# The second layer's norms as pairs of fp32r matmuls, and one scaling of x moved six steps

**Profiler page.** How to read it: one execution, slowest core, us unless ns; L and a number is a source line. 1 busy time by engine, 2 the same in 40 slices (tenths; PEclk the granted TensorE clock), 3 DMA queues, 4 the chain that set the end, 5 groups by cost and what they waited for, 6 DMA issues and landing times.

```text
span 970.8 us, 23913 instructions
## 1 busy us (share of the span) xinstructions
PE 949.8 (98%) x9426; PEld 789.3 (81%) x9426; DVE 666.2 (69%) x1074; ACT 404.6 (42%) x853; POOL 550.3 (57%) x441
## 2 busy tenths in 40 slices
PE   6989999999999999999999999999999999999998
PEld 4989988888888888888888888778888778888887
DVE  6887667576857756675425967788677799577670
ACT  5544333234333433433343545445633346344423
POOL 7798866566666666466242406688516788211134
PEclk9999999999999999999999999999999999999999
DMA  7654443435434343533242436443154341344201
GB/s 263 243 164 139 142 140 113 162 125 175 176 125 152 135 152 102 191 134 114 84 158 60 174 138 215 141 163 108 48 213 175 130 163 55 103 179 163 82 1 66
DMA packets 51360, 135.12 MB, mean 139 GB/s; under 512 B 7409, under 2 KB 10929, under 8 KB 51249
## 3 DMA queue, kind: packets, MB, share of 16 engines
q1 hardware_dynamic: 51248, 133.58, 39.7%
HBM read 107.30 MB, written 25.17 MB: 136 GB/s over the span
## 4 chain that ended last, share of the span: by engine, by line
PE 82%; POOL 7%; issue 5%; DVE 3%; DMA 1%; ACT 1%; SPq 0%; DVEq 0%; POOLq 0%; ACTq 0%
PE ps_down L954 8%; PE ps_down L955 7%; PE ps_down L956 7%; PE ps_val L954 6%; PE ps_val L955 6%; PE ps_val L956 6%; PE ps_gate L954 6%; PE ps_gate L955 6%; PE ps_gate L956 6%; PE ps_level L1063 4%; PE ps_level L1268 3%; PE ps_level L1270 3%; PE ps_level L1269 3%; PE ps_val L1268 1%; PE ps_val L1270 1%
## 5 line engine op out<-in xcount | busy, mean ns | idle before, releaser
L2068 POOL TENSOR_TENSOR h_lo<-h_raw,h_hi 128x512 fp32r<-128x512 f32 (+1 forms) x84 | 112.3, 1338 | 208.1 <-ACT h_hi L1380 199.3
L954 PE MATMUL ps_down<-h_hi,down_hi 128*128 128x512 f32 (+1 forms) x360 | 135.4, 376 | 0.8 <-POOL h_lo L2068 0.8
L955 PE MATMUL ps_down<-h_hi,down_lo 128*128 128x512 f32 (+1 forms) x360 | 132.6, 368 | 0.0
L956 PE MATMUL ps_down<-h_lo,down_hi 128*128 128x512 f32 (+1 forms) x360 | 132.6, 368 | 0.0
L1667 DVE TENSOR_TENSOR h_raw<-h_raw,ps_val 128x512 f32<-128x512 f32 (+1 forms) x84 | 51.1, 608 | 90.7 <-PE ps_val L956 88.6
L1380 ACT ACTIVATE h_hi<-h_raw 128x512 fp32r<-128x512 f32 (+1 forms) x84 | 48.0, 571 | 139.9 <-DVE h_raw L1667 139.9
L954 PE MATMUL ps_gate<-x_hi,up_weights 128*128 128x512 f32 (+1 forms) x252 | 94.5, 375 | 0.0
L954 PE MATMUL ps_val<-x_hi,up_weights 128*128 128x512 f32 (+1 forms) x249 | 90.4, 363 | 1.7 <-ACT y_last L1426 1.7
L955 PE MATMUL ps_gate<-x_hi,up_weights 128*128 128x512 f32 (+1 forms) x252 | 91.6, 363 | 0.0
L956 PE MATMUL ps_gate<-x_lo,up_weights 128*128 128x512 f32 (+1 forms) x252 | 91.6, 363 | 0.0
L955 PE MATMUL ps_val<-x_hi,up_weights 128*128 128x512 f32 (+1 forms) x249 | 90.1, 362 | 0.0
(11 more groups left out here) (296 smaller groups left out, 2366.2 us busy)
## 6 DMA issues: line engine op xcount, KB each, us to landing
ring<-sums_dram SPq DMA_DIRECT2D x72, 640.0 KB, 4.9
r_block<-in_r_blk_dram SPq DMA_DIRECT2D x22, 768.0 KB, 4.9
chunk_in<-in_a_t_dram SPq DMA_DIRECT2D x24, 512.0 KB, 3.7
chunk_in<-in_a_n_dram SPq DMA_DIRECT2D x22, 384.0 KB, 4.5
sums_dram<-sum_lo SPq DMA_DIRECT2D x24, 320.0 KB, 3.0
staging<-in_weights_dram SPq DMA_DIRECT2D x18, 384.0 KB, 4.0
raw<-in_blocks_dram SPq DMA_DIRECT2D x8, 576.0 KB, 5.9
sums_dram<-sum_hi SPq DMA_DIRECT2D x12, 320.0 KB, 2.4
```

What stands on the lines that cost most here:

```text
L954: nc.tensor.matmul(dst, w_hi, x_h, start=first, stop=False)
L955: nc.tensor.matmul(dst, w_lo, x_h, start=False, stop=False)
L956: return nc.tensor.matmul(dst, w_hi, x_l, start=False, stop=last)
L2068: nc.gpsimd.tensor_tensor(h_lo[:, f % 3, 0:WIDTH[t]], h_raw[:, f % 2, 0:WIDTH[t]], h_hi[:, f % 3, 0:WIDTH[t]].bitcast(F32), ALU.subtract). ...
```

**Old kernel.**

- time, median of 3 runs: 974.12 us (974.12 to 974.64)
- profiled execution: 972.65 us, span 970.8 us
- TensorE matmul busy: 949.8 us (98%)
- VectorE / ScalarE / GpSimd busy: 666.2 (69%) / 404.6 (42%) / 550.3 us (57%)
- chain that ended last: PE 82%, POOL 7%, issue 5%, DVE 3%

**Task.**

```python
def reference(**kwargs):
    ...
    x = np.ascontiguousarray(attn_out.transpose(0, 2, 1, 3)).reshape(B * S, H * D)   # 3072 x 384
    x = _moe_ref(x=x, **moe_kwargs)
    return _moe2_ref(x=x, **moe2_kwargs)

def _moe_ref(x, w_gate, w_val, w_out):            # 384 -> 1536 -> 384
    g = x @ w_gate
    silu = g * (1.0 / (1.0 + np.exp(-g)))
    val = x @ w_val
    return (silu * val @ w_out).astype(np.float32)

def _moe2_ref(x, w_gate, w_val, w_out, rms_g):
    rms = np.sqrt(np.mean(x * x, axis=-1, keepdims=True) + 1e-06)
    xn = x / rms * rms_g
    g = xn @ w_gate
    silu = g * (1.0 / (1.0 + np.exp(-g)))
    val = xn @ w_val
    return (silu * val @ w_out).astype(np.float32)
```

**Change tried.** The sum of squares is split into a high part, rounded on ScalarE, and a low part, subtracted on GpSimd; two fp32r matmuls with ones add into one bank in place of one fp32 matmul. In the first layer's last tile the norms and their inverses come one slot later. In a round, the additions for the second tile come one split of h earlier, its norm one step later, and the scaling of its x at step 12 in place of step 6 of the last triple.

```diff
-NORM_AT = (8, 9)
-INVERSE_AT = (12, 12)
+NORM_AT = (9, 10)
+INVERSE_AT = (13, 13)
 NORM_X_AT = (16, 17)
...
 SQUARE_STEP = (((0, 22), (0, 24), (0, 27)), ((2, 4), (2, 5), (2, 10)))
-NORM_STEP = ((1, 5), (2, 14))
-NORM_X = ((2, 0), (3, 6))
+SPLIT_SQUARES = ((0, 28), (2, 11))
+NORM_STEP = ((1, 5), (2, 15))
+NORM_X = ((2, 0), (3, 12))
...
-        ones = over("ones", [P, P], F32, "pow_nat")
+        ones = over("ones", [P, P], F32R, "pow_nat")
+        squares_hi = over("squares_hi", [P, TOK], F32R, "chunk_in", (2 * FREED + 1) * TOK)
+        squares_lo = over("squares_lo", [P, TOK], F32R, "chunk_in", 2 * FREED * TOK)
+        squares_hi1 = over("squares_hi1", [P, TOK], F32R, "chunk_in", (FREED - 1) * TOK)
+        squares_lo1 = over("squares_lo1", [P, TOK], F32R, "chunk_in", (FREED - 2) * TOK)
...
-                nc.tensor.matmul(place, ones[:, :], norm_of(k)[0], start=True, stop=True).then_inc(norm_summed, 1)
+                pe.wait_ge(squares_lo_done, k + 1)
+                hi, lo = squares_of(k)
+                nc.tensor.matmul(place, ones[:, :], hi, start=True, stop=False, skip_group_check=True)
+                nc.tensor.matmul(place, ones[:, :], lo, start=False, stop=True, skip_group_check=True)\
+                  .then_inc(norm_summed, 1)
...
+            def split_squares(k):
+
+                act.wait_ge(sq_added[k % 2], k // 2 * 2 + 2)
+                nc.scalar.activation(squares_of(k)[0], norm_of(k)[0], ACT.Copy).then_inc(squares_hi_done, 1)
...
+            def low_squares(k):
+                pool.wait_ge(squares_hi_done, k + 1)
+                hi, lo = squares_of(k)
+                nc.gpsimd.tensor_tensor(lo, norm_of(k)[0], hi.bitcast(F32), ALU.subtract)\
+                  .then_inc(squares_lo_done, 1)
...
                         for n in range(2):
-                            if r + 1 < ROUNDS and SQUARE_STEP[n][0][0] == q and n and i:
-                                add_squares(2 * r + 2 + n, i)
+                            if r + 1 < ROUNDS and SQUARE_STEP[n][0][0] == q and n and i < 2:
+                                add_squares(2 * r + 2 + n, i + 1)
+                                if i:
+                                    low_squares(2 * r + 2 + n)
```

More of the change, by code:

```diff
@@ L537, in turned, with squares_of @@
             return half_mean[:, k * 12:k * 12 + 12].rearrange("p (x j) -> p x j", x=3)
-        ones = over("ones", [P, P], F32, "pow_nat")
+        ones = over("ones", [P, P], F32R, "pow_nat")
[3 more added lines that the diff above has]
+        squares_lo1 = over("squares_lo1", [P, TOK], F32R, "chunk_in", (FREED - 2) * TOK)
+        def squares_of(k):
+            return (squares_hi1[:, :], squares_lo1[:, :]) if k == 1 else (squares_hi[:, :], squares_lo[:, :])
         def sum_of(p, most, last):
@@ L687, in build @@
         norm_step = sem("norm_step")
+        squares_hi_done = sem("squares_hi_done")
+        squares_lo_done = sem("squares_lo_done")
         down2_lo_dve = sem("down2_lo_dve")
@@ L1607, in _ @@
                             for kt in range(KT):
-                                if s == NORM_AT[k] - (5, 5, 2)[kt]:
+                                if s == NORM_AT[k] - (6, 6, 3)[kt]:
                                     square(k, kt)
@@ L1611, in _ @@
                                 copy_row(k)
+                        for k in range(2):
+                            if s == NORM_AT[k] - 1:
+                                split_squares(k)
                         for i, p in enumerate(MADE):
@@ L1634, in _ @@
                                     square(2 * r + 2 + n, kt)
+                            if r + 1 < ROUNDS and (q, s) == SPLIT_SQUARES[n]:
+                                split_squares(2 * r + 2 + n)
                         for m in range(KT):
@@ L2204, in _ @@
                     nc.gpsimd.memset(one_half[:, :], 1.5).then_inc(ones_done, 1)
-                    nc.gpsimd.memset(ones[:, :], 1.0).then_inc(ones_done, 1)
+                    nc.gpsimd.memset(ones[:, :].bitcast(F32), 1.0).then_inc(ones_done, 1)
                     pool.wait_ge(ones_done, 2)
@@ L2217, in _ @@
                     for k in range(2):
-                        if t == LAST and s == NORM_AT[k] - 4:
+                        if t == LAST and s == NORM_AT[k] - 5:
                             add_squares(k, 1)
+                        if t == LAST and s == NORM_AT[k] - 2:
+                            add_squares(k, 2)
                         if t == LAST and s == NORM_AT[k] - 1:
-                            add_squares(k, 2)
+                            low_squares(k)
                     at = t * SLOTS + s
@@ L2252, in _ @@
                         add_squares(2 * r + 2, 2)
+                        low_squares(2 * r + 2)
                     for n in range(2):
```

**Effect.** The kernel needs nearly the same time, 0.43% more.

The changed kernel is slower. It took 978.62 us (median of 6 runs, 976.89 to 979.71) against 974.12 us (6 runs, 972.59 to 974.64): the ratio is 1.0043, with a 95% interval of 1.0026 to 1.0060. The forecast was 970.7 us.

A forecast was written before the change was run, and what follows sets the result against it. TensorE was taken to bound the kernel from end to end. Norm matmuls 2.4, waits before the norm 0.7 and scaling x 0.6, less 0.3 us set aside, gave 3.4 us, so 970.7 us, between 969.3 and 972.2.

The forecast's parts named there:

- The saving per norm: At six norms on TensorE: two fp32r matmuls take 0.46 us instead of some 0.87 us, saving 0.41 us each, 2.4 us.
- The waits before the second tiles' norms: At 626.17 and 761.50 us the norm starts 0.35 us late for GpSimd's sum of squares; both waits go, 0.7 us.
- The term of 0.3 us: Set aside against the gain: Newton's chain and the splits of h behind it start up to 2 us later.
- the third term of the sum: Scaling x six steps later, in both rounds: half of TensorE's 1.2 us of waits for VectorE counted as won, 0.6 us.
- the sentence that it has slack: First layer's last tile: the inverse arrives a slot later on a VectorE already waiting for it; slack expected, no cost counted.
- The strongest way to a slower kernel: Later Newton chain, rounding, subtraction and late inverse cost some 2 us over three places, about 977 us; slower: 0.04.
- the chances: For the whole kernel: faster by over 0.2%: 0.83; within 0.2%: 0.13; slower: 0.04.
- its three places: h_lo and VectorE's additions held back in each round, and the first layer's tile by the late inverse; some 2 us each.

**Why the prediction was wrong.**

The main cause of the loss: the change saves 0.4 us of TensorE's stream at each of six norms, 2.4 us in all, and makes TensorE wait for GpSimd by 8.2 us where it waited 1.6 us in all before. 2.6 us of that are at the end of each of two rounds, since the scaling of x comes later, and 3.1 us in front of the two norms of the first layer's last tile, since the rounding of their squares comes late. The difference of 6.6 us less 2.4 us is 4.2 us; the stretch from where GpSimd fills the matrix of ones, ahead of the first norm, to the end grew by 4.8 us, from 480.4 to 485.2 us, and the measured medians by 4.5 us. The rest of the 4.8 us is in gaps between matmuls that are too small for the view of waits: the gaps added up, waits and norms included, grew from 7.97 to 12.55 us.

**The saving per norm was right.** The prediction put the fp32 norm at 0.87 us and the pair of fp32r matmuls at 0.46 us; the pair's starts in the trace after take 0.48 us to the next matmul. The page "FP8 and Floating Point Precision" of the Trainium skill (section "TensorE Precision Notes") says that true FP32 takes four passes through the array. This trace agrees: 0.87 us is 3.8 times the 0.23 us of one fp32r matmul. With pairs at four norms alone (both in the first layer's last tile, their rounding a slot earlier, and the first tile's of each round), and with the second tiles' norms and the scaling of x as in the kernel before, the same stretch took 479.3 us, 1.1 us less than in the kernel before; the ratio of the times, 1.0004 (0.9986 to 1.0021), is too wide to show or to exclude that.

**The waits before the second tiles' norms went, as predicted (0.7 us), but the step that paid for it was not free.** The prediction let the norm start one step and two down parts later and counted only a possible wait of TensorE for the split of h behind Newton's chain, 0.3 us. What it costs goes through VectorE. With the norm of the kernel before one step later and nothing else changed, TensorE's wait behind the scaling of x grew from 0.4 to 1.5 and 1.4 us in the two rounds. The later Newton chain pushes two of GpSimd's splits of h into VectorE's scaling, where one fell before, and the scaling then takes 4.15 us and not 3.10 us. Where none falls into it, it takes 2.06 us. Each split adds 1.04 us. The term of 0.3 us was sized by the wrong reader: no wait for the split of h behind Newton's chain appeared, and about 1.1 us a round more appeared at VectorE.

**The step that failed in the rounds** is the third term of the sum: that moving the scaling of x six steps later wins 0.6 us, half of the 1.2 us that TensorE waited for VectorE. It won all of them, since no split of h falls into the scaling there, and lost more. The prediction looked at what the scaling holds up on VectorE and not at who waits for its result: GpSimd makes the sums of x from it, and the splits of h stand in the same queue behind those sums. In the kernel before, GpSimd was idle for 2.02 us in front of these sums; with the scaling at step 12 and nothing else changed it idled 5.67 us, TensorE waited 2.6 us a round for low parts of h, and the kernel took 1.0042 (1.0027 to 1.0058) of the time; its stretch from the filling of the ones grew by 3.5 of the 4.8 us. In the changed kernel GpSimd idles 3.96 us and TensorE waits the same 2.6 us. Putting two of these splits ahead of sums hardly changed it (2.3 us a round, ratio 1.0033, 1.0013 to 1.0052): the waits moved to the next splits.

Putting the scaling back at step 6 in the changed kernel does not undo the loss either (976.08 us beside 972.24 us of the kernel before). The waits in the last tile are still there, and Newton's chain is late: the 2.6 us of waits a round become 1.6 us. With the rounding in the last tile a slot earlier as well it took 974.54 us. In its profile 1.6 us belong to a fall of the granted clock and 0.8 us to one wait at the start of the first round, which the kernel with the rounding alone moved, the same code up to there, doesn't have. Without them the stretch would be 0.7 us shorter than in the kernel before, and its four executions at a mean granted clock of 0.993 took 971.8 us on average, beside 972.4 us for those of the kernel before at this clock; the mean over all 12 was 0.990. What lowered it isn't shown. So the two moves belong together. With the later norm a round loses 1.6 us at step 6 and 2.6 us at step 12, where the kernel before lost 0.6 us behind the scaling.

**The step that failed in the first layer's last tile** is the sentence that it has slack. The prediction looked at the inverse, which does come later without harm on TensorE, and not at whether the new inputs of the norm are ready. The norm was moved one slot later (some 2.1 us) for the sake of rounding and subtraction, which take 0.6 and 1.3 us, but the rounding was queued on ScalarE behind the high part of h of the slot that TensorE had just finished. It started at 512.25 us, though the sum of squares was there at 508.84, and TensorE waited 1.43 and 1.66 us. With rounding and subtraction queued a slot earlier and nothing else changed, both waits vanished, the stretch from the filling of the ones took 481.2 us in place of 485.2 us, and the ratio to the kernel before fell to 1.0019 (1.0004 to 1.0034).

**The strongest way to a slower kernel** was named in the prediction with these places, a time of 977 us and a chance of 4%. Its places and its time were close to what happened, and that is in part luck, since its reasons were others: the low parts of h came late by the later scaling and not by Newton's chain, and in the last tile the rounding was late and not the inverse. Its own terms, three times 2 us less 2.4 us, give 977.7 us beside the 978.62 us measured. The sum and the chances did not follow it, and its three places were never priced one by one: the queue position of the rounding, and the next reader of the scaled x, could be read from the code and the timeline before.

What stays open: an all-fp32r version that is faster than the kernel before. With the norms of the second tiles at step 14 and GpSimd's low part ahead of a split of h, TensorE waited 1.04 us before each of these norms, since rounding and subtraction add 2.16 us to a path that had none to spare; the ratio was 0.9999 (0.9977 to 1.0021). Squares made earlier than at steps 4, 5 and 10 weren't tried.

**What to carry to other kernels.**

When work is moved later on an engine that has time to spare, look at who reads its result, and at what stands behind that reader in its own in-order queue; the wait on TensorE here came 17 us after the scaling's end (659.7 to 676.96 us). A cheaper instruction on the bottleneck engine that needs two more operations on its input path is only a saving where that path has slack: price the path (here 2.16 us) against the slack at every place where it is used. And where a new operation goes into a queue, the slot number does not say when it runs: it runs behind what that slot's other work waits for.

**What the runs showed of the hardware.**

VectorE and GpSimd slow each other by kind of operand. VectorE's sums with both inputs in SBUF took up to 1.78 us while GpSimd was at work in the kernel before, and 0.68 us where GpSimd was idle at their start; GpSimd's split of h beside such sums took 1.74 us, and 1.30 us without them. VectorE's sums with one input in PSUM took 0.67 us also beside a working GpSimd (the last row; GpSimd was busy from 652.01 on):

```profile
647.07 1.78 DVE L1936 TENSOR_TENSOR h_second<-h_second,room_b 128x512 f32<-128x512 f32 x1
...
651.80 0.68 DVE L1936 TENSOR_TENSOR room_a<-room_a,room_c 128x512 f32<-128x512 f32 x1
...
653.00 0.67 DVE L1926 TENSOR_TENSOR h_second<-ps_val,h_second 128x512 f32<-128x512 f32 x1
```

The page "SBUF — State Buffer" of the Trainium skill (section "Who interferes with whom") says that a VectorE instruction with two SBUF inputs contends with a GpSimd instruction that reads SBUF. These rows agree, and the scaling's three lengths (2.06, 3.10 and 4.14 us with no, one and two of GpSimd's splits of h in it) give the price.

The first layer's same code took up to 5 us more or less: GpSimd filled the ones at 484.67 us in one profile of these kernels and at 489.81 us in another. In the first 50 us the granted clock was 0.93 in the profile before and 0.86 after. A comparison of 2 us is better made from an event behind that.

With the rounding a slot earlier and the scaling back at step 6, the granted clock fell once in this stretch of the profiled execution, behind a wait of 1.42 us, and came back. The table by stretches (us, PE busy, clock, DMA share, GB/s):

```profile
656.00:660.00 4.00, 3.33 (x9) 0.71 0.00 0
660.00:680.00 20.00, 20.00 (x86) 0.97 0.40 131
```

Eight gaps between starts there were 0.16 to 0.35 us longer than 0.228 us, 1.7 us in all, and 1.6 us beside the same matmuls of the kernel with the scaling alone put back; most starts lay some 0.43 us apart, as at the lower of the two levels (1.2 GHz). In the 60 us ahead of the wait TensorE had not been idle for more than 0.1 us at a time. The same wait of 1.4 us with the scaling alone put back, after as long a stretch of work, left the matmuls behind it at 0.23 us, so the wait alone does not decide it.
